# Chunked attention and two FFNs: five tiles done directly become three, with the attention moved inside them

### Which function is being tuned?

```python
def _attn_ref(q, k, v, mem_k, mem_v):          # 4 batches, 8 heads, 768 tokens, 64 wide, 8 memory tokens
    chunk, left_ctx, right_ctx = (32, 16, 8)
    ...
        scores = scale * np.matmul(q_c, k_full.transpose(0, 1, 3, 2))   # mem + window of the chunk
        scores = scores - np.max(scores, axis=-1, keepdims=True)
        a = np.exp(scores)
        a = a / (np.sum(a, axis=-1, keepdims=True) + 1e-09)
        out[:, :, c_start:c_end] = np.matmul(a, v_full)

def _moe_ref(x, w_in, w_out, s, b):            # 3072 tokens, d_model 512, d_ff 2048
    r = np.maximum(x @ w_in, 0.0)
    return (s * (r * r) + b) @ w_out

def _moe2_ref(x, w_in, w_out):
    h = x @ w_in
    return (h * (1.0 / (1.0 + np.exp(-1.702 * h)))) @ w_out

def reference(**kwargs):
    attn_out = _attn_ref(**attn_kwargs)
    x = attn_out.transpose(0, 2, 1, 3).reshape(B * S, H * D)
    return _moe2_ref(_moe_ref(x, ...), ...)
```

### Which lines change?

M0 goes from 5 to 3: tiles 3 and 4 (480 tokens each) become a block, like tiles 5 and 6. All 28 jobs now stand in the 48 steps of the three tiles of 384, one every 36 places (a step and a half). One hidden bank serves all steps but one, and the bank so freed (`bank_x`) takes the transposed probabilities and the attention's output. The square reads the relu's copy in SBUF instead of the bank. GpSimd normalizes all jobs, and for all but the first three slices also rounds `w_out` to its high part. The preparation of the first block stands in steps 8 to 15 of tile 2.

```diff
-SCORE, PROBS, ATTEND, LATE = range(4)
-PLACE = (0, 36, 58, 80)
+FIRST_PLACE, STRIDE = 24, 36
 MASKED = -3.0e38
 
 
 SIZES = (384, 384, 384, 480, 480, 480, 480) + (512,) * 6
-M0, M1, MT = 5, 7, len(SIZES)
+M0, M1, MT = 3, 7, len(SIZES)
 XMAX, TMAX = max(SIZES[:M0]), max(SIZES)
 
 
-RUNS = (tuple(range(0, 4)), tuple(range(4, 8)), (8, 9, 22, 23, 10, 11), (12, 13, 24, 14, 15, 16),
-        (17, 18, 25, 26, 27, 19, 20, 21), (28, 29, 30, 31))
-ORDER = sum(RUNS, ())
-
-LAST_STEPS = 9
+ORDER = tuple(range(0, 8)) + tuple(range(12, 16)) + tuple(range(8, 12)) + tuple(range(16, 32))
...
-def timetable():
-
-    at = {}
-    for mm in range(M0):
-        jobs = range(FIRST - 1 if mm == 0 else first_job(mm + 1), first_job(mm + 2))
-
-        first, places = (24, 24 * NF - 24) if mm == 0 else (24 * NF * mm, 24 * (LAST_STEPS if mm == M0 - 1 else NF))
-        for i, n in enumerate(jobs):
-            for kind in (SCORE, PROBS, ATTEND, LATE):
-                at.setdefault((kind, first + places * (100 * i + PLACE[kind]) // (100 * len(jobs))), []).append(n)
-    return at
-
-
-AT = timetable()
...
+def job_at(place):
+    n, left = divmod(place - FIRST_PLACE, STRIDE)
+    return FIRST + n if left == 0 else -1
...
-        XSLOT = 2 * KT * XMAX
+        XSLOT = 3840
...
+            return raw_area(2 * KT * XMAX + nth_aside(n) % 2 * HP * QT, HP * QT).rearrange("p (k t) -> p k t", k=HP)
...
-        hid = psum[4:6]
         bank_of = psum[4:8]
         bank = psum[6:8]
+        bank_x = psum[5]
+
+        def hid(step):
+
+            return psum[5] if step == 1 else psum[4]
...
-        X2_STEPS = {9: B22, 10: B21, 11: B11, 12: T1, 13: T3, 14: T2, 15: T4}
-        SUM_STEPS = {11: T2, 12: T4}
+        X2_STEPS = {8: B22, 9: B21, 10: B11, 12: T1, 13: T3, 14: T2, 15: T4}
+        SUM_STEPS = {12: T2, 13: T4}
         ROWS_STEP = 14
-        W_OUT_STEPS = {13: 0, 15: 1}
+        W_OUT_STEP = 15
...
+                if f >= EARLY:
+                    pool.wait_ge(w_out_loaded[w_slot(f)], 16 * w_turn(f))
+                    nc.gpsimd.tensor_copy(wout_hi(f), raw).then_inc(w_hi_out, 1)
...
-                        for n in jobs_at(SCORE, pos - 18):
-                            if there(n + 1) and pool_normalizes(n + 1):
-                                normalize(n + 1, 0)
-                        for n in jobs_at(SCORE, pos - 24):
-                            if there(n + 1) and pool_normalizes(n + 1):
-                                normalize(n + 1, 1)
+                        for half in range(2):
+                            n = job_at(pos - 22 - 10 * half)
+                            if there(n):
+                                normalize(n, half)
...
-                if n == FIRST + 1:
-                    pe.wait_ge(max_ready, H * nth(FIRST))
-                elif there(n - 2):
-                    if half == 0:
-                        pe.wait_ge(pT_ready, 2 * nth(n - 2) - 1)
-                    else:
-                        pe.wait_ge(x_ready, nth(n - 2))
+                    if there(n - 1):
+                        pe.wait_ge(max_ready, H * nth(n - 1))
...
-            def transpose_probs(n):
-                if there(n + 1):
-                    pe.wait_ge(max_ready, H * nth(n + 1))
+            def transpose_probs(n, half):
+                if half:
+                    pe.wait_ge(pT_ready, 2 * nth(n) - 1)
+                elif there(n - 1):
+                    pe.wait_ge(x_ready, nth(n - 1))
                 else:
-                    pe.wait_ge(x_ready, nth(n - 1))
-                for half in range(2):
-                    pe.wait_ge(probs_ready, 2 * nth(n) - 1 + half)
-                    for h in range(4):
-                        last = nc.tensor.transpose(bank[half][:, h * QT:(h + 1) * QT], probs[:, n % 2, 4 * half + h, :],
-                                                   ident[0:QT, 0:QT])
-                    last.then_inc(probs_transposed, 1)
+                    pe.wait_ge(nonlin_done, 2)
+                pe.wait_ge(probs_ready, 2 * nth(n) - 1 + half)
+                for h in range(4):
+                    last = nc.tensor.transpose(bank_x[:, h * QT:(h + 1) * QT], probs[:, n % 2, 4 * half + h, :],
+                                               ident[0:QT, 0:QT])
+                last.then_inc(probs_transposed, 1)
 
             def attend(n):
                 pe.wait_ge(v_loaded[n % 2], 32 * ((n - FIRST) // 2 + 1))
@@ -839,33 +808,36 @@
                 for hp in range(HP):
                     for e in range(2):
                         h = 2 * hp + e
-                        last = nc.tensor.matmul(bank[1][e * D:(e + 1) * D, hp * QT:(hp + 1) * QT],
+                        last = nc.tensor.matmul(bank_x[e * D:(e + 1) * D, hp * QT:(hp + 1) * QT],
                                                 v_steady[:, n % 2, h * D:(h + 1) * D], pT[:, h * QT:(h + 1) * QT],
                                                 start=True, stop=True)
                 last.then_inc(attended, 1)
 
             def attention_at(place):
-                for n in jobs_at(SCORE, place):
-                    if there(n + 1) and there(n):
-                        score(n + 1)
-                for n in jobs_at(PROBS, place):
-                    if there(n):
-                        transpose_probs(n)
-                for n in jobs_at(ATTEND, place):
-                    if there(n + 2):
-                        transpose_qk(n + 2, 0)
-                    if there(n):
-                        attend(n)
-                for n in jobs_at(LATE, place):
-                    if there(n + 2):
-                        transpose_qk(n + 2, 1)
+                n = job_at(place)
+                if there(n) and n > FIRST:
+                    score(n)
+                n = job_at(place - 9)
+                if there(n - 1):
+                    transpose_probs(n - 1, 0)
+                n = job_at(place - 15)
+                if there(n - 1):
+                    transpose_probs(n - 1, 1)
+                n = job_at(place - 23)
+                if there(n - 1):
+                    attend(n - 1)
+                n = job_at(place - 26)
+                if there(n) and there(n + 1):
+                    transpose_qk(n + 1, 0)
+                    transpose_qk(n + 1, 1)
+
             def first_product(mm, f, kts=range(KT)):
                 step = NF * mm + f
                 n = size_of(mm)
                 if step >= 2:
-                    pe.wait_ge(gated_done, step - 1)
+                    pe.wait_ge(nonlin_done, step if step > 2 else 1)
                 pe.wait_ge(w_in_ready, f + 1)
-                dst = hid[f % 2][:, 0:n]
+                dst = hid(step)[:, 0:n]
...
-                        pe.wait_ge(gated_done, NF * M0 - 1)
+                        pe.wait_ge(nonlin_done, NF * M0)
+                        pe.wait_ge(max_ready, H * nth(JOBS - 1))
+                        pe.wait_ge(x_ready, nth(JOBS - 1))
                     else:
                         pe.wait_ge(c11_ready, q)
                     pe.wait_ge(rows_ready, q + 1)
                 elif j == P_S2T2 and q:
                     pe.wait_ge(u3_ready, q)
-                elif j == P_S1T1:
-                    if q == 0:
-                        pe.wait_ge(gated_done, NF * M0)
-                    else:
-                        pe.wait_ge(c22_ready, q)
...
-            def normalize(n, half):
-                act.wait_ge(inv_ready, 2 * nth(n) - 1 + half)
-                for h in range(4 * half, 4 * half + 4):
-                    last = nc.scalar.activation(probs[:, n % 2, h, :], probs[:, n % 2, h, :], ACT.Copy,
-                                                scale=inv_total[:, n % 2, h:h + 1])
-                last.then_inc(probs_ready, 1)
...
-                for n in jobs_at(ATTEND, place - 2):
-                    if there(n + 2):
-                        copy_qk(n + 2, 0)
-                for n in jobs_at(LATE, place - 3):
-                    if there(n + 2):
-                        copy_qk(n + 2, 1)
-                for n in jobs_at(ATTEND, place - 6):
+                n = job_at(place - 26)
+                if there(n - 1):
+                    copy_x_hi(n - 1)
+                for h, late in enumerate((8, 9, 11, 13, 16, 18, 20, 22)):
+                    n = job_at(place - late)
                     if there(n):
-                        copy_x_hi(n)
-                for n in jobs_at(SCORE, place - 6):
-                    if there(n + 1) and there(n):
-                        exp(n + 1, 0)
-                for n in jobs_at(SCORE, place - 11):
-                    if there(n + 1) and there(n):
-                        exp(n + 1, 1)
-                for n in jobs_at(SCORE, place - 24):
-                    if there(n + 1) and there(n) and not pool_normalizes(n + 1):
-                        normalize(n + 1, 0)
-                for n in jobs_at(SCORE, place - 28):
-                    if there(n + 1) and there(n) and not pool_normalizes(n + 1):
```

(170 more changed lines are left out.)

63 lines of the change are left out of this document (24 added, 39 removed).

### What does the profiler show before the change?

How to read it: one execution, slowest core, us unless ns; L and a number is a source line. 1 busy time by engine, 2 the same in 40 slices (tenths; PEclk the granted TensorE clock), 3 DMA queues, 4 the chain that set the end, 5 groups by cost and what they waited for, 6 DMA issues and landing times.

```text
span 1156.0 us, 17904 instructions
## 1 busy us (share of the span) xinstructions
PE 1148.0 (99%) x6362; PEld 985.6 (85%) x6362; DVE 769.0 (67%) x1597; ACT 588.0 (51%) x1351; POOL 340.1 (29%) x308
## 2 busy tenths in 40 slices
PE   8999999999999999999999999999999999999998
PEld 5899999999888888888888888888888888888887
DVE  6555555555554454577889677979578887677663
ACT  6765554545555453455356554447344465444352
POOL 3654111111111111335550244620345511344300
PEclk9999999999999999999999999999999999999999
DMA  8863322322322230124224234224232333222231
GB/s 153 185 151 88 77 58 44 78 57 44 86 65 58 52 105 6 37 73 174 79 73 135 82 107 146 73 73 146 73 133 101 95 108 111 94 63 64 72 119 64
DMA packets 167679, 104.19 MB, mean 90 GB/s; under 512 B 99495, under 2 KB 144039, under 8 KB 167591
## 3 DMA queue, kind: packets, MB, share of 16 engines
q1 hardware_dynamic: 166368, 102.82, 32.3%
q10 hardware_dynamic: 1223, 0.23, 0.1%
HBM read 89.26 MB, written 13.76 MB: 89 GB/s over the span
## 4 chain that ended last, share of the span: by engine, by line
PE 97%; DVE 1%; ACT 1%; POOL 0%; issue 0%; DVEq 0%; POOLq 0%; ACTq 0%
PE psum L945 26%; PE psum L904 23%; PE psum L902 23%; PE psum L878 16%; PE psum L820 2%; PE psum L842 2%; PE psum L832 2%; PE psum L811 1%; PE psum L810 1%; PE psum L744 1%; PE psum L779 0%; PE psum L792 0%; PE psum L769 0%; DVE ffn L1430 0%; DVE ffn L1381 0%
## 5 line engine op out<-in xcount | busy, mean ns | idle before, releaser
L945 PE MATMUL psum<-weights 128*128 128x512 f32 (+1 forms) x1344 | 337.6, 386 | 0.0
L945 PEld LDWEIGHTS psum<-weights 128*128 128x128 f32 x1344 | 252.2, 188 | 49.2
L904 PE MATMUL psum<-g_hi,weights 128*128 128x384 f32 (+1 forms) x768 | 218.0, 361 | 0.6 <-DVE g_lo L1436 0.6
L878 PE MATMUL psum<-arena,weights 128*128 128x384 f32 (+1 forms) x960 | 210.6, 360 | 0.0
L878 PEld LDWEIGHTS psum<-arena,weights 128*128 128x128 f32 x960 | 169.9, 188 | 15.0
L1473 DVE TENSOR_TENSOR arena_raw<-psum,arena_raw 128x512 f32<-128x512 f32 (+1 forms) x160 | 109.0, 681 | 85.5 <-PE psum L945 83.7
L904 PEld LDWEIGHTS psum<-g_hi,weights 128*128 128x128 f32 x768 | 141.1, 188 | 13.9 <-DVE g_lo L1436 1.3
L904 PE MATMUL psum<-g_lo,weights 128*128 128x384 f32 (+1 forms) x384 | 139.6, 364 | 0.0
L684 POOL TENSOR_TENSOR arena_raw<-arena_raw,ffn 96x512 f32<-96x512 f32 x48 | 50.2, 1049 | 286.8 <-DVE ffn L1386 286.8
L902 PE MATMUL psum<-weights,g_hi 128*128 128x512 f32 x384 | 118.3, 389 | 0.0
L652 POOL TENSOR_TENSOR arena_raw<-arena_raw 128x256 f32<-128x256 f32 x32 | 28.1, 879 | 305.2 <-DMA arena_raw<-in_moe_w_in_dram 186.9
(11 more groups left out here) (126 smaller groups left out, 1869.3 us busy)
## 6 DMA issues: line engine op xcount, KB each, us to landing
arena_raw<-in_moe_w_out_dram SPq DMA_DIRECT2D x128, 256.0 KB, 3.9
arena_raw<-in_moe_w_in_dram SPq DMA_DIRECT2D x64, 256.0 KB, 3.1
arena_raw<-in_k_dram SPq DMA_DIRECT2D x31, 240.0 KB
arena_raw<-in_v_dram SPq DMA_DIRECT2D x30, 240.0 KB
arena_raw<-x_scratch SPq DMA_DIRECT2D x3, 2048.0 KB, 9.7
arena_raw<-in_q_dram SPq DMA_DIRECT2D x31, 192.0 KB
out_dram<-result SPq DMA_DIRECT2D x5, 1024.0 KB, 5.1
result<-in_moe_w_in_dram SPq DMA_DIRECT2D x16, 256.0 KB, 3.7
```

Source lines behind the costliest of these rows:

```text
L878: last = nc.tensor.matmul(dst, w[:, kt * P:(kt + 1) * P], x, start=(kt + i == 0), stop=(kt == KT - 1 and i == 2))
L904: last = nc.tensor.matmul(acc[c][:, 0:n], w[:, piece], g, start=start, stop=stop)
L945: last = nc.tensor.matmul(bank_of[bank][:, 0:width(i)], w[:, k * P:(k + 1) * P], x[:, k, :], start=(k + t == 0), stop=(k == 1 and t == 2))
```

### How long did it take before?

| what | value |
| --- | --- |
| median of 3 runs | 1157.83 us |
| the profiled execution, its span | 1157.81 us, 1156.0 us |
| granted TensorE clock, mean | 1.00 |
| PE busy over the span | 1148.0 us (99%) |
| DVE, ACT, POOL busy | 769.0 (67%), 588.0 (51%), 340.1 us (29%) |
| chain that ended last | PE 97%, DVE 1%, ACT 1% |
| 160 to 210 us: PE, DVE, ACT, POOL busy | 50.00, 26.93, 26.38, 6.89 us |
| 430 to 520 us: PE, DVE, ACT, POOL busy | 90.00, 49.59, 39.34, 21.72 us |
| 30 to 60 us: PE, POOL busy, DMA share | 28.95, 20.70 us, 0.79 |

### What was predicted before the run?

TensorE was taken to bound the kernel, busy for 99% of the span. The sum was 1157.8 - 10.4 for dropped matmuls + 4 for stalls, about 1151.5 us, with a range of 1146.5 to 1161.

### Did it help?

New time over old: 1.0089, so slower.

The changed kernel took 1167.74 us (median of 4 runs, 1167.43 to 1168.65) against 1157.72 us before: ratio 1.0089, 95% interval 1.0077 to 1.0101, so 10.0 us slower. The forecast was 1151.5 us.

The account below looks back on a forecast made before the run.

Parts of the forecast that it names:

- what the block takes from TensorE: Tiles 3 and 4 as a block: 48 matmuls of 480 columns go, at 0.217 us each, 10.4 us off.
- the sum's second term: About 4 us of TensorE stalls, at the end of tile 2 and the start and second block of 480 columns.
- The forecast's way to the slower side: ScalarE and VectorE late in most of 42 woven steps, 0.35 us each: about 1166 us; slower by over 0.2%: 0.19.
- 78%: ScalarE's forecast load in the woven steps: 7.9 us of work in each job's 10.0 us; VectorE about as full.
- the steps where the forecast had expected stalls: Tile 2: steps 8 to 10 add about 1 us of operand rounding; steps 12 to 15, only 4.3 us long, hold block preparation.

### Why was the prediction wrong?

**The main cause.** The change moved the normalization of the first woven jobs from ScalarE to GpSimd and put ten jobs instead of about four in tile 0, where GpSimd also splits the weights. GpSimd takes its work in order, so a normalization waited behind up to seven pieces of splitting, 7.7 us of work between 39.6 and 47.5 us, and behind a weight transfer. TensorE waited 8.4 us for normalizations in five stops and ran part of 44 to 60 us at the lower clock. With nothing changed but the order on GpSimd, normalizations first, the kernel took 1157.1 us instead of 1167.7: 10.6 us. From 30 to 150 us TensorE then idled 7.7 us less, and the granted clock from 30 to 60 us was 0.94 instead of 0.83, worth up to 3.3 us. This order made the difference between the measured loss and a tie.

**Right: what the block takes from TensorE.** The forecast had 48 matmuls of 480 columns at 0.217 us, 10.4 us. The traces give 153.5 us for the new block's 720 matmuls, 0.213 us each, and so about 10.2 us for 48 fewer, by estimate. The two blocks of 480 columns added no stalls, though the forecast had seen some there: TensorE was busy for every microsecond from 360 to 683 us.

**Wrong: the sum's second term, "about 4 us" of stalls.** It was about 20 us: 10.0 by which the kernel became slower and 10.2 saved. TensorE idled 14.6 us in the disturbed stretches of the direct part (10.0 from 30 to 120 us, 1.7 to 180, 2.9 from 300 to 360), where it had idled 1.5 us before (1.0 from 30 to 60 and 0.5 from 400 to 430 us), and the granted clock was 0.83 over 30 to 60 us, worth up to 0.17 x 30 = 5 us. That is 13 us more idling and up to 5 us of clock, at most 18 of the 20; the last 2 or more are not placed. The step that failed was this term: it was reckoned by how full the engines are, and only for ScalarE and VectorE. GpSimd's amount fits in tile 0 (65.2 of the 90 us from 30 to 120 us are busy). Its order, and what it waits for in that order, held up the normalizations, and they stood nowhere in the sum.

**Wrong: where the danger was seen.** The forecast's way to the slower side was ScalarE and VectorE late in most of the woven steps. In 180 to 300 us TensorE did not idle once; a job came every 10.1 us, as forecast, for example with its scores at 126.7, 136.8 and 146.9 us. ScalarE was not 78% but 61% busy (73.4 of 120 us), mostly because the read of the accumulator, 0.19 us, overlaps the next exponential: exponentials start 0.39 us apart, where the forecast had 0.578. VectorE, forecast about as full, was 57% busy (68.1 us). The single hidden bank never stopped TensorE there. It did so near the end of tile 2, for 1.6 us, in the steps where the forecast had expected stalls.

**A part of the rest.** With the order put right, about 8 us of stops remain: 2.5 us idle and a granted clock of 0.83 in 40 to 50 us (together up to 4.2), 1.0 us at 150 to 180, and 2.9 us at 300 to 360 us, where the last job's steps and the first block's preparation stand together. Less the 1.5 us that TensorE had idled before, these take up to 7 of the 10.2 us saved. The reordered kernel gained about half a microsecond, so 2 to 3 us more are open, as in the changed kernel. Of the 2.5 us idle, 1.8 are a wait for ScalarE's copies of the second job's q and k, and 0.7 for GpSimd. With the rounding of `w_out` put back on ScalarE as well, the wait for GpSimd went, that for ScalarE's copies grew from 1.8 to 3.8 us, in two stops, and the kernel took 1158.3 us. With the first job normalized on ScalarE, beside both orders changed, that stop grew to 5.9 us, 1159.2 us in all. How to remove it, and the stops at the end of tile 2, was not tried.

**The loop.** The stops that came back every two jobs, at 77, 98 and 121 us, closed a loop: TensorE waited for GpSimd's normalization, this for the weight slice ahead of it, the slice for its transfer, and the transfer for its issue by SyncE, behind attention loads that wait for TensorE. With the weight loads issued ahead of the attention's, and nothing else changed, they vanished (TensorE 30.00 of 30 us busy from 60 to 90 and from 90 to 120 us) and the kernel took 1162.1 us, 5.7 us less.

### What carries over to other kernels?

When latency-critical work moves to an engine with time to spare, ask what stands ahead of it in that engine's order and what that in turn waits for, not only how much is there. Producers that run steps ahead (here the splitting of weights) belong behind the consumer's urgent piece in every step; where a queue issues prefetches behind loads that wait for the consumer, the chain can close into a loop. Moving the urgent piece back, or moving other work away, has its price on the engine that takes it: here ScalarE's copies of q and k came later in all four kernels in which it got work back. Check each loss against a stretch free of it: here 180 to 300 us, without one stop, showed before any run that the density of the attention alone was not the cause.

### What was not expected of the hardware?

The square's source moved from PSUM to SBUF, and its time beside GpSimd became unsteady. The same operation (count, ns min/median/max), before with one operand in PSUM and after with both in SBUF:

```profile
L1430 DVE SCALAR_TENSOR_TENSOR ffn<-psum,columns,ffn x80: 601/618/720, 35.9 to 499.7; 128x384 f32<-128x384 f32 x48, 128x480 f32<-128x480 f32 x32
```

```profile
L1379 DVE SCALAR_TENSOR_TENSOR ffn<-ffn,columns x48: 607/619/1984, 36.2 to 355.7; 128x384 f32<-128x384 f32 x48
```

The median stays at 0.62 us, the longest goes from 0.72 to 1.98 us. That longest one starts at 332.8 us, during a GpSimd operation of 2.25 us; behind it in VectorE's order stands the copy for which TensorE then waited 0.9 us. A 96x4 addition on VectorE, with a median of 0.17 us, took 1.24 us beside a GpSimd subtraction of 1.47 us; this is not the change's, as before it the longest was 1.22 us. The Trainium skill, "SBUF — State Buffer", section "SBUF: two separate sides", says that VectorE and GpSimd share a port pair which one of them holds for a whole instruction, VectorE among other cases when both its inputs are in SBUF and GpSimd reads SBUF; the 0.72 us with one of the two tiles in SBUF and the 1.98 us with both agree with it. How much of the change's loss this is was not measured: no run put the square's source back.

A stop cost more than its idle time. From 40 to 44 us TensorE was busy for 2.15 of 4 us, and in the next 4 us the granted clock was 0.57; a matmul of 384 columns there took 0.53 us by the records, where at 1.00, at 49.42 us, it took 0.34 (two stretches, with the columns as above, then two matmuls):

```profile
40.00:44.00 4.00, 2.15 (x23) 1.86 (x23) 3.87 (x6) 3.48 (x12) 3.84 (x5) 1.00 1.04 199
44.00:48.00 4.00, 3.38 (x17) 2.73 (x13) 2.46 (x10) 1.27 (x6) 3.92 (x4) 0.57 1.08 236
...
44.94 0.53 PE L876 MATMUL psum<-g_lo,weights 128*128 128x384 f32 x1
...
49.42 0.34 PE L876 MATMUL psum<-g_lo,weights 128*128 128x384 f32 x1
```

(0.57 and 1.00 are shares of 2.4 GHz; a share between 0.5 and 1.00 is a stretch partly at 1.2 GHz.)
